# Feature-map transpositions moved beside the next pair's first probability transpositions, and the last three token tiles finished one by one

## The diff under test

In each pair but the first, the transpositions of the feature map (`tr_phi`) move behind the value products of block 3, to stand directly ahead of the pair's probability transpositions of group 0. In the last chunk of the output stage, each of the three token tiles is counted on a semaphore of its own (`o_last`) when its last matmul ends. ScalarE copies and stores the first and the third; VectorE copies the second, and SyncE issues its store.

```diff
--- before.py
+++ after.py
@@ -243,6 +243,8 @@
         f_done = sem("f_done")
         y_read = sem("y_read")
         o_read = sem("o_read")
+        o_last = sem("o_last")
+        o_middle = sem("o_middle")
         y_out = [sem(f"y_out{i}") for i in range(2)]
 
 
@@ -529,6 +531,8 @@
                         load_hid(m)
             for m in range(B1_TILES + 2 * HS_RING, B_TILES):
                 load_hid(m)
+            sp.wait_ge(o_middle, 1)
+            sp.dma_start(out[HB * 5 + P:HB * 5 + 2 * P, :], yo[:, 1, 1]).then_inc(y_out[1], 16)
             for i in range(2):
                 sp.wait_ge(y_out[i], 3 * 3 * 16)
 
@@ -704,9 +708,9 @@
                 value_part(n, 1, 1)
                 value_part(n, 0, 2)
                 value_part(n, 1, 2)
-                tr_phi(m)
                 value_part(n, 0, 3)
                 value_part(n, 1, 3)
+                tr_phi(m)
                 prob_transposes(m, par, 0)
                 value_part(n, 0, 4)
                 value_part(n, 1, 4)
@@ -830,7 +834,10 @@
                     last = three(psum[:, bank * BANK:(bank + 1) * BANK],
                                  hh[:, m % HS_RING, 0, col], hh[:, m % HS_RING, 1, col],
                                  w[:, 0], w[:, 1], f == 0, f == F2 - 1)
-                last.then_inc(f_done, 1)
+                    if (c, f) == (5, F2 - 1):
+                        last.then_inc(o_last, 1)
+                if (c, f) != (5, F2 - 1):
+                    last.then_inc(f_done, 1)
 
             pe.wait_ge(g_step, 1)
             zeros(10)
@@ -1170,6 +1177,9 @@
                 combine(n)
             for m in range(B1_TILES + 4, B_TILES):
                 hh_lo_op(m)
+            dve.wait_ge(y_out[1], 48 * 2)
+            dve.wait_ge(o_last, 2)
+            nc.vector.tensor_copy(yo[:, 1, 1], psum[:, 6 * BANK:7 * BANK]).then_inc(o_middle, 1)
 
 
         @block.scalar
@@ -1439,6 +1449,17 @@
                     act.dma_start(out[token:token + P, :], yo[:, c % 2, t]
                                   ).then_inc(y_out[c % 2], 16)
 
+            def read_last():
+
+                act.wait_ge(y_out[1], 48 * 2)
+                for t in (0, 2):
+                    act.wait_ge(o_last, t + 1)
+                    nc.scalar.copy(yo[:, 1, t], psum[:, (5 + t) * BANK:(6 + t) * BANK]
+                                   ).then_inc(o_read, 1)
+                    token = HB * 5 + P * t
+                    act.wait_ge(o_read, 3 * 5 + t // 2 + 1)
+                    act.dma_start(out[token:token + P, :], yo[:, 1, t]).then_inc(y_out[1], 16)
+
             hi_p(PAIRS - 1, 1)
             hi_p(PAIRS - 1, 2)
             hi_p(PAIRS - 1, 3)
@@ -1484,7 +1505,7 @@
                     wo_hi_op(14 + m - B1_TILES)
                 if m > B1_TILES and (m - B1_TILES) % F2 == 0:
                     read_out((m - B1_TILES) // F2 - 1)
-            read_out((B_TILES - B1_TILES) // F2 - 1)
+            read_last()
 
 
         @block.gpsimd
```

## What the kernel has to compute

```python
# q, k, v: [4, 8, 576, 64]
scores = where(causal, -1e9, q @ k.T / sqrt(64))
a = softmax(scores); local = a @ v
q_p = where(q > 0, q, exp(q) - 1) + 1                 # the feature map
mem_out = (q_p @ M_prev) / ((q_p * z_prev).sum(-1) + 1e-6)
g = sigmoid(beta)
x = (g * mem_out + (1 - g) * local)                   # -> [2304, 512]
x = (silu(x @ w_gate) * (x @ w_val)) @ w_out          # d_ff 1536
h = x @ w_in                                          # d_ff 2048
out = (h * sigmoid(1.702 * h)) @ w_out2               # [2304, 512]
```

## Where the time went without the edit

| | |
|---|---|
| median of 3 runs | 1060.78 us (1059.7 to 1061.31) |
| profiled execution, its own time | 1059.22 us |
| its span | 1057.4 us |
| PE (TensorE matmul) busy | 1035.1 us, 98% |
| DVE (VectorE) busy | 558.5 us, 53% |
| ACT (ScalarE) busy | 571.4 us, 54% |
| POOL (GpSimd) busy | 447.3 us, 42% |
| granted TensorE clock | 0.999 of full |

### Its profile

The page is one execution under the profiler, slowest core; times in us unless marked ns, Lnnn a source line. Parts: engine busy times, 40 slices in busy tenths (PEclk is TensorE's granted clock), DMA queues, the critical chain, the costliest instruction groups (busy, mean ns, idle before and its releaser), DMA issues.

```text
span 1057.4 us, 18762 instructions
## 1 busy us (share of the span) xinstructions
PE 1035.1 (98%) x6162; PEld 965.0 (91%) x6162; DVE 558.5 (53%) x1233; ACT 571.4 (54%) x1280; POOL 447.3 (42%) x434
## 2 busy tenths in 40 slices
PE   7999999998899999999999999999999999999998
PEld 5888888887899999999999999999999988888886
DVE  6888888888985444444553434346223342222221
ACT  5888888897655344443633334376555743223331
POOL 7777878897665043250623302073431840000000
PEclk9999999999999999999999999999999999999999
DMA  6322232220112312215153432134444454344442
GB/s 172 71 55 54 65 69 53 53 46 23 48 63 93 115 58 100 93 61 197 67 155 96 131 91 90 44 120 140 165 159 156 161 189 133 103 126 127 126 127 66
DMA packets 128051, 107.33 MB, mean 102 GB/s; under 512 B 66672, under 2 KB 121968, under 8 KB 127856
## 3 DMA queue, kind: packets, MB, share of 16 engines
q1 hardware_dynamic: 124336, 101.49, 31.6%
q10 hardware_dynamic: 3648, 4.98, 1.4%
HBM read 68.69 MB, written 37.75 MB: 101 GB/s over the span
## 4 chain that ended last, share of the span: by engine, by line
PE 87%; DVE 6%; issue 3%; POOL 1%; ACT 1%; DVEq 0%; DMA 0%; SPq 0%; POOLq 0%; ACTq 0%
PE psum L568 27%; PE psum L570 26%; PE psum L569 26%; PE psum L631 3%; PE psum L603 3%; DVE pT_l L939 2%; PE psum L544 2%; DVE xop L1029 1%; DVE prob L948 1%; POOL prob L1556 0%; DVE negmax L948 0%; DVE rowsum L959 0%; POOL phi_s L1524 0%; DMA beta_b<-in_beta_dram 0%; DVEq L945 0%
## 5 line engine op out<-in xcount | busy, mean ns | idle before, releaser
L568 PE MATMUL psum<-xop,wop 128*128 128x384 f32 x840 | 281.1, 335 | 4.7 <-ACT u L1350 2.9
L570 PE MATMUL psum<-xop,wop 128*128 128x384 f32 x840 | 280.6, 334 | 0.0
L569 PE MATMUL psum<-xop,wop 128*128 128x384 f32 x840 | 280.6, 334 | 0.0
L1035 DVE TENSOR_TENSOR hh<-hs,hh 128x384 fp32r<-128x384 f32 x168 | 111.6, 673 | 200.1 <-ACT hh L1344 199.8
L1344 ACT CAST hh<-hs 128x384 fp32r<-128x384 f32 x168 | 86.1, 513 | 211.8 <-PE psum L570 200.5
L568 PEld LDWEIGHTS psum<-xop,wop 128*128 128x128 f32 x840 | 157.7, 188 | 6.3 <-issue 6.3
L569 PEld LDWEIGHTS psum<-xop,wop 128*128 128x128 f32 x840 | 157.7, 188 | 0.0
L570 PEld LDWEIGHTS psum<-xop,wop 128*128 128x128 f32 x840 | 157.7, 188 | 0.0
L1580 POOL TENSOR_TENSOR wop<-wst,wop 128x512 fp32r<-128x512 f32 x60 | 80.5, 1362 | 89.4 <-ACT wop L1244 89.3
L568 PE MATMUL psum<-wo,hh 128*128 128x512 f32 x288 | 112.1, 389 | 0.0
L570 PE MATMUL psum<-wo,hh 128*128 128x512 f32 x288 | 112.1, 389 | 0.0
(11 more groups left out here) (156 smaller groups left out, 2052.0 us busy)
## 6 DMA issues: line engine op xcount, KB each, us to landing
hid<-v_ring SPq DMA_DIRECT2D x168, 192.0 KB, 1.9
hs<-hid SPq DMA_DIRECT2D x168, 192.0 KB, 2.4
wst<-in_moe_w_in_dram SPq DMA_DIRECT2D x10, 512.0 KB, 4.6
out_dram<-yo ACTq DMA_DIRECT2D x18, 256.0 KB, 3.1
q_in<-in_q_dram SPq DMA_DIRECT2D x32, 128.0 KB, 2.4
v_in<-in_v_dram SPq DMA_DIRECT2D x32, 128.0 KB, 2.2
wo_raw<-in_moe_w_out_dram SPq DMA_DIRECT2D x16, 256.0 KB, 3.4
k_in<-in_k_dram SPq DMA_DIRECT2D x30, 128.0 KB, 2.4
```

The costliest lines, as they stand in the source:

```text
L568: nc.tensor.matmul(dst, ah, bh, start=start, stop=False, skip_group_check=True)
L569: nc.tensor.matmul(dst, ah, bl, start=False, stop=False, skip_group_check=True)
L570: return nc.tensor.matmul(dst, al, bh, start=False, stop=stop, skip_group_check=True)
L1035: nc.vector.tensor_tensor(hh[:, slot, 1], hs[:, slot], hh[:, slot, 0], ALU.subtract).then_inc(hh_lo, 1)
```

## Timing with the edit

Run time went up by 0.75%.

The changed kernel took 1067.91 us (median of 6 runs, 1067.32 to 1068.99) against 1060.35 us for the kernel before beside it: a ratio of 1.0075, with a 95% interval of 1.0063 to 1.0086, or 7.6 us slower. The profiled execution took 1067.32 us with a span of 1065.5 us.

What follows compares the result with a forecast made beforehand. TensorE is 98% busy, but in the attention pairs order and waits were taken to set the pace. 1060.8 + 10.5 (15 pairs x 0.7) - 1.5 for the end = 1069.8 us, range 1064.0 to 1073.0 us.

Steps and rivals of the forecast that it cites:

- The transpositions fill a wait that exists anyway: Attention pairs, before block 3: the five feature-map transpositions run while TensorE awaits VectorE's low half, with 0.29 us still idle.
- The move delays what follows by 0.54 us on TensorE: Behind block 3: the five transpositions push the probability transpositions from 159.70 to near 160.24, about 0.54 us of issue.
- VectorE's later low half makes it 0.7 us a pair: Via ScalarE's feature-map copy, VectorE's next low half comes 0.79 us later, 0.54 by TensorE alone; 15 x 0.7 = 10.5 us slower.
- A shorter end, 1.5 us: Output stage's end: two tiles copied and stored while TensorE works, one copy and store left; 1 to 2 us earlier.
- The way to the other side, in which the wait goes away: Before block 3: low half comes earlier, 0.29 us saved in each of 15 pairs, 1054.9 us; chance of faster 0.09.

## Looking back

### Why the prediction was right, and by how much its terms were off

The forecast of about 9 us slower, with a range of 1064 to 1073 us, held: 1067.91 us, against 1060.35 us before. **The main cause is that five feature-map transpositions, 0.55 us of TensorE work, left a wait that they used to fill and were put behind it.** With the transpositions back in their old place and the new end kept, the kernel took 1058.88 us: the place alone costs 9.0 us, and the new end gives 1.2 us back. The forecast had 10.5 and 1.5 us for the two; both were too large, and the errors offset each other only a little.

- *The transpositions fill a wait that exists anyway: right.* Ahead of the block 3 matmuls TensorE waits for VectorE's low half of the last probability group. Before, the weight load there stood idle for 0.29 us, with the transpositions just done; after, it stood idle for 0.86 us. The low half did not come earlier for the move: from the last weight load of block 2 to the first of block 3 it was 1.05 us in both kernels.
- *The move delays what follows by 0.54 us on TensorE: right.* The start of the probability transpositions moved from 0.76 to 1.30 us after the start of block 3. The period of a pair went from 15.23 to 15.75 us, and the chain of waits shows the transpositions as a new link of 0.55 us. The Trainium skill ("PSUM — Partial Sum Buffer", section "Engine vs sequencer instructions") says that matmuls start and complete in program order; the trace agrees, since the transpositions stayed behind the waiting block 3 for 0.60 us of idle TensorE. It is the author of the program who has to put work that is ready into the wait.
- *VectorE's later low half makes it 0.7 us a pair: mis-sized.* This term was put between 0.54 us by TensorE and 0.79 us by ScalarE's copies. VectorE did start later, 2.66 instead of 2.02 us behind block 3 (0.64 us and not 0.79), but the pair's period grew by only 0.52 to 0.55 us. With the copies and the probability transpositions put first, VectorE started at 2.02 us again and the kernel still took 1068.02 us. So ScalarE's copy order carried none of the loss, and the term should have been 0.55 us: 15 x 0.55 = 8.3 us instead of 10.5. That is most of the 9.0 us which the runs give to the place. The other 0.7 us lies in the last two pair periods, which grew by 1.15 and 0.68 us: in the first of them a small VectorE step took 0.99 us in place of 0.21, and TensorE waited 0.57 us for the row maxima behind it. Why that step took longer was not tested.
- *A shorter end, 1.5 us: right in kind, a little large.* The span's end came 3.7 instead of 4.9 us after the last matmul's start, 1.1 us; alone, the new end measured 1.2 us (ratio 0.9988, 0.9979 to 0.9997). Of the two tiles that were to be stored while TensorE still works only the first was: the second's store was issued at 1062.30, when the last matmul, started at 1061.76, had ended.
- *The way to the other side, in which the wait goes away: it did not happen,* since nothing in the change makes the low half earlier. When the low half was made earlier in VectorE's order, the changed kernel fell to 1061.56 us, and with that the old and the new place of the transpositions stood 0.5 us apart (1062.06 and 1061.56). So the loss hangs on how late that low half comes, and not on the transpositions' place as such; the reordering brought waits of its own, so the size of this dependence is not cleanly measured. A saving from having two groups of transpositions side by side was not seen: the moved ones took 0.55 us on the chain, and the way from block 3 to the next scores grew by 0.54 us (1.78 to 2.32).

### What to carry to other kernels

Work that depends on nothing nearby may be there to fill a wait: before moving it, look at what the engine waits for right behind it, and whether the releaser would come any earlier. If not, expect the work's whole time to be added to the loop, as here. And when two chains seem to carry the same delay, sum only the one that the next iteration really waits for: here VectorE was 0.64 us late and TensorE 0.54 us, and TensorE's figure was the cost. Making a releaser earlier by reordering a busy engine delays what it overtakes: the earlier low half took 6.4 us off the changed kernel, but with the old order it gave two new waits of 0.23 and 0.24 us and lost 3.2 us.

### What the runs showed of the hardware

TensorE's granted clock fell in short stretches of some profiled executions. In the changed kernel's windows (us, busy us of PE, PEld, DVE, ACT and POOL with counts, then the granted clock, DMA share and GB/s) it fell at 270 to 280 us, where the last pair's value products end and the feed-forward layers begin:

```profile
265.00:270.00 5.00, 3.81 (x30) 3.29 (x28) 4.76 (x7) 4.69 (x10) 4.43 (x3) 1.00 0.01 3
270.00:275.00 5.00, 4.24 (x20) 3.98 (x21) 5.00 (x7) 2.51 (x4) 0.91 (x2) 0.72 0.64 210
275.00:280.00 5.00, 5.00 (x20) 5.00 (x19) 5.00 (x3) 2.85 (x6) 4.92 (x3) 0.60 0.00 0
```

TensorE had been busy for 3.81 of the 5 us before it. The changed kernel's clock was also 0.89 at 5 to 20 us. With the new end alone it was 0.89 at 5 to 20 us and 0.91 at 20 to 40 us, and in the profiled execution of the kernel before it stayed at 1.00 in all these stretches. Matmuls of 384 columns took up to 667 ns in the changed kernel instead of 334, the lower of the two levels, 1.2 instead of 2.4 GHz. The pair periods above are read from stretches at 1.00, so these falls are no part of them. Over all executions with a clock on record, the mean was 0.991 to 0.999 for the kernel before and 0.995 to 0.998 for the changed one; what a fall adds to a single execution was not measured.
